# Sorted gates and tokens in 16-byte rows, results stored in halves, an earlier load of the first block, and its gate multiply on VectorE

### Which function is being tuned?

```python
state = gamma[None, :, None, None] * state + np.einsum('bhd,bhe->bhde', k[:, :, t], v[:, :, t])
y[:, :, t] = scale * np.einsum('bhd,bhde->bhe', q[:, :, t], state)      # S = 768 steps, B = 2, H = 8, D = 64

logits = x @ w_gate                                                     # x: 1536 x 512, E = 8
expert_idx = np.argmax(logits, axis=1)
gate_w = probs[np.arange(N), expert_idx]
h = np.maximum(np.einsum('ecd,edf->ecf', disp, w1), 0.0)                # F = 1024, disp: rows of x by expert
y = np.einsum('ecf,efd->ecd', h, w2)
out[i] = gate_w[i] * y[expert_idx[i], pos[i]]

h = x @ w_in                                                            # 512 -> 2048
P = a[0] + a[1] * h + a[2] * h2 + a[3] * h3
Q = 1.0 + np.abs(b[0]) * np.abs(h) + np.abs(b[1]) * h2
g = P / (Q + 1e-06)
return (g @ w_out).astype(np.float32)                                   # 2048 -> 512
```

### What was edited?

The sorted gates and token numbers become one table of 16-byte rows (gate twice, number twice), written by 12 indirect transfers, three behind the stores of the first four experts, ahead of the gather. SyncE then reads the gates out of the table with a strided transfer and writes them as a plain row again; token numbers are read strided. The result of an expert is stored in two halves with a semaphore each, and ScalarE waits for its own half only. The loads of the first block wait for the stores of the first five experts and no longer for the seventh. VectorE multiplies by the gates in GpSimd's place, in the last expert behind the last weight split and in the blocks one step before the split. The first two steps of the last layer keep their polynomial in osb and don't wait for the last store.

```diff
...
     gate_row = nc.dram_tensor("gate_row", (NTOK, 1), F32, kind="Internal").ap()
-    token_row = nc.dram_tensor("token_row", (NTOK, 1), U32, kind="Internal").ap()
+    table = nc.dram_tensor("table", (NTOK, 4), U32, kind="Internal").ap()
 
...
         gsum = sb(ctx, "gsum", [P, NT])
-        gate_all = sb(ctx, "gate_all", [P, NT])
-        token_no = sb(ctx, "token_no", [P, NT], U32)
+        rec = sb(ctx, "rec", [P, NT, 4], U32)
         token_at = sb(ctx, "token_at", [P, NT], U32)
...
         def dve_coef(e):
-            e.wait_ge(s_par, 16 * 2)
+            e.wait_ge(s_par, 16 * 3)
             e.scalar_tensor_tensor(out=coef[:, 4:6], in0=ab[:, 4:6], scalar=-1.0, in1=ab[:, 4:6], op0=ALU.mult,
...
             e.tensor_tensor(place_all[:, :], off_all[:, :], pt_all[:, :], ALU.add).then_inc(s_slot, 1)
-            e.tensor_copy(token_no[:, :], cc("token")).then_inc(s_slot, 1)
+            e.tensor_copy(rec[:, :, 2:4], cc("token")[:, :, None].to_broadcast([P, NT, 2])).then_inc(s_slot, 1)
 
...
             e.wait_ge(s_gate, 2)
-            e.reciprocal(gate_all[:, :], esum[:, :]).then_inc(s_gate, 1)
+            e.reciprocal(rec[:, :, 0:2].bitcast(F32), esum[:, :, None].to_broadcast([P, NT, 2])).then_inc(s_gate, 1)
 
...
             for t in tiles:
-                to = bass.IndirectOffsetOnAxis(ap=place_all[:, t:t + 1], axis=0)
-                e.indirect_dma_start(gate_row[:, :], to, gate_all[:, t:t + 1], None).then_inc(s_tab, 16)
-                e.indirect_dma_start(token_row[:, :], to, token_no[:, t:t + 1], None).then_inc(s_tab, 16)
+                e.indirect_dma_start(table[:, :], bass.IndirectOffsetOnAxis(ap=place_all[:, t:t + 1], axis=0),
+                                     rec[:, t, :], None).then_inc(s_tab, 16)
 
...
                 self.mm1, self.hH, self.hL, self.mm2 = (sem(f"{tag}_{n}") for n in ("mm1", "hH", "hL", "mm2"))
-                self.yl, self.ys, self.yst = (sem(f"{tag}_{n}") for n in ("yl", "ys", "yst"))
+                self.yl, self.ys = sem(f"{tag}_yl"), sem(f"{tag}_ys")
+                self.yst = [sem(f"{tag}_yst{b}") for b in range(2)]
 
...
             e = nc.gpsimd
-            e.wait_ge(s_xz, 16)
+            e.wait_ge(s_par, 16 * 3)
             for t in range(2):
...
             n = r.n
-            wait(e, r.yst, (i * 2 + par) * 16)
+            wait(e, r.yst[b], (i * 2 + par) * 16)
             e.wait_ge(r.mm2, (i * 2 + par) * 2 + (b + 1))
...
 
-        def store_y(e, r, x):
-
-            e.wait_ge(r.ys, 2 * (x + 1))
-            wait(e, r.yst, 16 * x)
+        def store_y(e, r, x, b):
+
+            e.wait_ge(r.ys, 2 * x + b + 1)
+            wait(e, r.yst[b], 16 * x)
             n, skip = (r.n, 0) if x % r.halves == 0 else (SLOTS - r.n, r.n)
...
             to = e.value_load(start_at[0:1, x // r.halves:x // r.halves + 1], min_val=0, max_val=NTOK)
-            e.dma_start(ybuf.rearrange("(j p) n -> p j n", p=P)[:, :, bass.ds(to + skip, n)], ysb[:, :, 0:n]).then_inc(r.yst, 16)
+            e.dma_start(ybuf.rearrange("(j p) n -> p j n", p=P)[:, 2 * b:2 * b + 2, bass.ds(to + skip, n)],
+                        ysb[:, 2 * b:2 * b + 2, 0:n]).then_inc(r.yst[b], 16)
+
+        def stored(e, x):
+
+            for b in range(2):
+                e.wait_ge(main.yst[b], 16 * x)
 
...
 
-        def pool_x2_ready(r, s):
-            e = nc.gpsimd
+        def dve_x2_ready(r, s):
+            e = nc.vector
             if r.each:
...
 
-        def pool_x2(bk, s):
-
-            e = nc.gpsimd
+        def dve_x2(bk, s):
+
+            e = nc.vector
             e.wait_ge(s_ga[s % 2], (x2_no(bk, s) // 2 + 1) * 32)
...
             dve_split(r, i, par, 1, 3)
+            for s in range(TB):
+                dve_x2_ready(ready, s)
             for c in range(1, WC):
...
             wait(e, s_d, n - 1)
-            if n == 0:
-                e.wait_ge(main.yst, 16 * E)
-            e.activation(pa[o][:, :], h[:, :], ACT.Identity, scale=ab[:, 3:4], bias=ab[:, 2:3]).then_inc(s_w, 1)
+            if n == 2:
+                stored(e, E)
+            e.activation(terms(n)[:, :], h[:, :], ACT.Identity, scale=ab[:, 3:4], bias=ab[:, 2:3]).then_inc(s_w, 1)
+
+        def terms(n):
+
+            return pa[n % 2] if n >= 2 else osb[:, 2 + n, :]
 
...
             e.wait_ge(s_w, 3 * n + 3)
-            e.tensor_tensor(pa[n % 2][:, :], pa[n % 2][:, :], sq[n % 2][:, :], ALU.mult).then_inc(s_p, 1)
+            e.tensor_tensor(terms(n)[:, :], terms(n)[:, :], sq[n % 2][:, :], ALU.mult).then_inc(s_p, 1)
 
...
             e.wait_ge(s_p, n + 1)
-            e.scalar_tensor_tensor(out=pa[n % 2][:, :], in0=h_bank(n)[:, :], scalar=ab[:, 1:2], in1=pa[n % 2][:, :],
+            e.scalar_tensor_tensor(out=terms(n)[:, :], in0=h_bank(n)[:, :], scalar=ab[:, 1:2], in1=terms(n)[:, :],
                                    op0=ALU.mult, op1=ALU.add).then_inc(s_hf, 1)
...
                 e.wait_ge(s_m2, outs(n - GB))
-            e.scalar_tensor_tensor(out=gH[n % GB][:, :], in0=pa[n % 2][:, :], scalar=ab[:, 0:1], in1=rc[n % 2][:, :],
+            e.scalar_tensor_tensor(out=gH[n % GB][:, :], in0=terms(n)[:, :], scalar=ab[:, 0:1], in1=rc[n % 2][:, :],
                                    op0=ALU.add, op1=ALU.mult).then_inc(s_gh, 1)
...
             e.wait_ge(s_vq, n + 1)
-            e.scalar_tensor_tensor(out=dv[:, :], in0=pa[n % 2][:, :], scalar=ab[:, 0:1], in1=dv[:, :],
+            e.scalar_tensor_tensor(out=dv[:, :], in0=terms(n)[:, :], scalar=ab[:, 0:1], in1=dv[:, :],
                                    op0=ALU.add, op1=ALU.subtract).then_inc(s_d, 1)
...
 
-        AHEAD = 8
+        AHEAD = 6
 
...
                     pool_o(bk - 1, s)
-            s = next_x2(bk, f, AHEAD - 2)
-            if s is not None:
-                pool_x2(bk + 1, s)
-
         def dve_block(bk, f):
...
                 dve_x2L(bk + 1, s)
+            s = next_x2(bk, f, AHEAD - 1)
+            if s is not None:
+                dve_x2(bk + 1, s)
 
...
                 sp_pair(main, i)
+            gates = cc("before")[0:NT, :]
+            e.wait_ge(s_tab, NT * 16)
+            e.dma_start(gates, table[:, 0].bitcast(F32).rearrange("(t p) -> t p", p=P), allow_slow_non_contiguous=True).then_inc(s_rec, 16)
+            e.wait_ge(s_rec, 16)
+            e.dma_start(gate_row.rearrange("(t p) o -> t (p o)", p=P), gates).then_inc(s_rec, 16)
+            e.wait_ge(s_rec, 32)
             e.wait_ge(main.wL[0], WC * (E - 1))
             load_win_ready(ready)
-            e.wait_ge(s_tab, 2 * NT * 16)
             e.wait_ge(main.wL[1], WC * (E - 1))
-            e.wait_ge(main.yst, 16 * (E - 1))
+            stored(e, E - 3)
             sp_x2_ready(ready)
-            e.dma_start(token_at[:, :], token_row.rearrange("(t p) o -> p (t o)", p=P),
-                        allow_slow_non_contiguous=True).then_inc(s_rec, 16)
+            e.dma_start(token_at[:, :], table[:, 2].rearrange("(t p) -> p t", p=P), allow_slow_non_contiguous=True).then_inc(s_rec, 16)
 
...
             spilled(e, n, body, redo)
-            e.wait_ge(main.yst, 16 * E)
+            stored(e, E)
             for c in range(2, 4):
...
             for x in range(3, E):
-                store_y(e, main, x - 3)
+                for b in range(2):
+                    store_y(e, main, x - 3, b)
+                if x < 7:
+                    pool_order(range((x - 3) * 3, (x - 2) * 3))
                 pool_x_gather(main, x)
-                if x < 6:
-                    pool_order(range((x - 3) * TB, (x - 2) * TB))
-            for x in range(E - 3, E - 1):
-                store_y(e, main, x)
+            for b in range(2):
+                store_y(e, main, E - 3, b)
+            store_y(e, main, E - 2, 0)
+            store_y(e, main, E - 2, 1)
+            for b in range(2):
+                store_y(e, main, E - 1, b)
             n = crowded(e)
-            for s in range(TB):
-                pool_x2_ready(ready, s)
-            store_y(e, main, E - 1)
 
             def body():
+                e.wait_ge(s_rec, (3 + KD) * 16)
                 for x in range(2):
                     pool_x_gather(spill, x)
-                e.wait_ge(s_rec, (1 + KD) * 16)
                 for x in range(2, spill.steps):
                     pool_x_gather(spill, x)
-                    store_y(e, spill, x - 2)
+                    for b in range(2):
+                        store_y(e, spill, x - 2, b)
                 for x in range(spill.steps - 2, spill.steps):
-                    store_y(e, spill, x)
-
-            def redo():
-                for s in range(TB):
-                    pool_x2_ready(again, s)
-            spilled(e, n, body, redo)
-            e.wait_ge(s_rec, 16)
+                    for b in range(2):
+                        store_y(e, spill, x, b)
+
+            spilled(e, n, body, lambda: None)
+            e.wait_ge(s_rec, 48)
             blocks(pool_block)
...
```

(14 more changed lines are left out.)

### Where does the old version spend its time?

How to read it: one execution, slowest core, us unless ns; L and a number is a source line. 1 busy time by engine, 2 the same in 40 slices (tenths; PEclk the granted TensorE clock), 3 DMA queues, 4 the chain that set the end, 5 groups by cost and what they waited for, 6 DMA issues and landing times.

```text
span 549.5 us, 8968 instructions
## 1 busy us (share of the span) xinstructions
PE 512.4 (93%) x3284; PEld 440.8 (80%) x3284; DVE 437.7 (80%) x765; ACT 317.4 (58%) x497; POOL 122.0 (22%) x125
## 2 busy tenths in 40 slices
PE   7999999999898969999778999999999999999993
PEld 5888889999798959998657888778888888888882
DVE  3578787976567746879969999999989998888882
ACT  2455546655556545577547864767565657565640
POOL 3534452054838301003302001005001002000002
PEclk9999999999989989999889999999999999999998
DMA  9999969889999999504060000002001001000001
GB/s 190 223 266 238 293 230 393 340 313 220 187 150 263 138 337 380 209 1 131 5 235 1 1 24 25 24 25 78 1 10 39 0 1 40 38 1 0 1 1 76
DMA packets 70176, 70.44 MB, mean 128 GB/s; under 512 B 42225, under 2 KB 50033, under 8 KB 70130
## 3 DMA queue, kind: packets, MB, share of 16 engines
q1 hardware_dynamic: 64978, 58.48, 39.6%
q0 software_dynamic: 4032, 11.03, 6.8%
q10 hardware_dynamic: 1120, 0.35, 0.3%
HBM read 59.86 MB, written 9.98 MB: 127 GB/s over the span
## 4 chain that ended last, share of the span: by engine, by line
PE 51%; DMA 16%; DVE 14%; issue 7%; SPq 4%; POOL 4%; ACT 3%; POOLq 1%; DVEq 0%; ACTq 0%
DMA raw<-in_moe_w_dram 9%; DMA ybuf<-ysb 5%; SPq L1709 4%; PE yrows L967 3%; PE yrows L969 3%; PE yrows L968 3%; PE up_high L969 3%; PE up_high L968 3%; PE up_high L967 3%; PE up_low L967 3%; PE up_low L969 3%; PE middle L969 3%; PE up_low L968 3%; PE middle L968 3%; PE middle L967 3%
## 5 line engine op out<-in xcount | busy, mean ns | idle before, releaser
L891 DVE TENSOR_TENSOR T<-raw,T 128x1024 fp32r<-128x1024 f32 x60 | 71.8, 1224 | 8.7 <-ACT T L885 8.7
L885 ACT ACTIVATE T<-raw 128x1024 fp32r<-128x1024 f32 x60 | 60.4, 1061 | 7.1 <-PE yrows L974 4.5
L1545 ACT ACTIVATE rc<-wa,cst 128x512 f32<-128x512 f32 x48 | 34.8, 726 | 34.1 <-DVE wa L1552 29.9
L1552 DVE SCALAR_TENSOR_TENSOR wa<-sq,coef,wa 128x512 f32<-128x512 f32 x48 | 36.9, 769 | 20.8 <-ACT wa L1533 20.5
L973 PE MATMUL up_low<-xHL,T 128*128 128x448 f32 x120 | 42.7, 405 | 10.4 <-DVE hs L1048 9.2
L1614 POOL DMA_INDIRECT out_dram<-osb,token_at x12 | 12.8, 1066 | 144.5 <-ACT osb L1602 141.8
L973 PE MATMUL middle<-hHL,T 128*128 128x448 f32 x128 | 42.2, 383 | 1.5 <-DVE hHL L1056 1.3
L967 PE MATMUL up_low<-x2H,T 128*128 128x512 f32 x96 | 38.2, 398 | 5.5 <-DVE x2L L1390 3.5
L967 PE MATMUL yrows<-T,gL 128*128 128x512 f32 x96 | 37.9, 395 | 5.2 <-DVE gL L1593 5.2
L973 PE MATMUL up_high<-xHL,T 128*128 128x448 f32 x128 | 41.1, 375 | 0.0
L973 PE MATMUL yrows<-hHL,T 128*128 128x448 f32 x128 | 40.6, 375 | 0.0
(11 more groups left out here) (207 smaller groups left out, 1411.0 us busy)
## 6 DMA issues: line engine op xcount, KB each, us to landing
raw<-in_moe_w_dram SPq DMA_DIRECT2D x14, 2048.0 KB, 20.3
raw<-in_moe_w_dram SPq DMA_DIRECT2D x8, 512.0 KB, 5.0
w_out_raw<-in_moe_w_out_dram SPq DMA_DIRECT2D x4, 1024.0 KB, 18.2
ybuf<-ysb POOLq DMA_DIRECT2D x8, 448.0 KB, 7.0
qin<-in_q_dram SPq DMA_DIRECT2D x12, 256.0 KB, 5.2
kin<-in_k_dram SPq DMA_DIRECT2D x12, 256.0 KB, 5.9
vin<-in_v_dram SPq DMA_DIRECT2D x12, 256.0 KB, 5.6
xbuf<-xt SPq DMA_DIRECT2D x12, 256.0 KB, 4.2
```

The lines of the kernel that those rows point to most:

```text
L885: e.activation(W[w][:, 0, cols], raws[par][:, w, cols], ACT.Copy).then_inc(r.wH[w], 1)
L891: e.tensor_tensor(W[w][:, 1, cols], raws[par][:, w, cols], W[w][:, 0, cols].bitcast(F32), ALU.subtract).then_inc(r.wL[w], 1)
L1545: e.activation(rc[o][:, :], wa[o][:, :], ACT.Ln, bias=cc("qeps")).then_inc(s_rc, 1)
L1552: e.scalar_tensor_tensor(out=wa[n % 2][:, :], in0=sq[n % 2][:, :], scalar=coef[:, 5:6], in1=wa[n % 2][:, :], op0=ALU.mult, op1=ALU.add).th ...
```

### How fast was the old version?

| | us |
|---|---|
| median of 3 runs | 546.42 |
| lowest and highest | 544.07 to 548.7 |
| profiled execution, own time | 551.17 |
| its span | 549.5 |
| busy in the span: TensorE (PE) | 512.4 |
| VectorE (DVE) | 437.7 |
| ScalarE (ACT) | 317.4 |
| GpSimd (POOL) | 122.0 |

### Faster or slower?

Run time went down by 3.2%.

The kernel after takes 527.38 us (median of four runs, 526.64 to 529.35), the kernel before 545.25 us in the runs beside it (541.74 to 548.7). The ratio is 0.968, with a 95% interval of 0.961 to 0.975. The forecast was 532 us, between 524 and 541.

What follows compares the result with a forecast made beforehand. TensorE was taken to bound nearly all of the kernel, idling in the two places changed: 546.4 - 7 - 8.5 = 530.9, with a little loss 532 us, 8 in 10 between 524 and 541.

Steps and rivals of the forecast that it cites:

- The prediction's 7 us: Experts, 130 to 210 us: 7 of TensorE's 10.1 idle us were counted as gained, mostly waits behind a late store of ysb.
- 3.1 of the 10.1 idle us: Experts, 130 to 210 us: idle time not counted as gained, since three scatters move to round four and weight loads stay slow.
- half as many small packets: Experts, 130 to 210 us: with both store changes, should take most waits behind the late ysb store; 7 us together.
- stores by halves: Experts, 130 to 210 us: one of three changes to take most waits behind the ysb store; 7 us together.
- stores issued ahead of the scatters: Experts, 130 to 210 us: the ysb store no longer lands late behind small scatters; part of the joint 7 us.
- forecast at 8.5 us: Change to the last layer, 250 to 290 us: slow GpSimd multiplies, store wait and low clock go, counted as 8.5 us.
- the wait for the last store: Start of the last layer: ScalarE's 5.2 us wait for the last store goes; part of the 8.5 us.
- the slow multiplies on GpSimd: Start of the last layer: two GpSimd multiplies in 6.61 us, TensorE 3.53 us late; their removal is part of 8.5 us.
- The forecast's loss of 1.1 us: Whole kernel: a little may be lost, so the sum of 530.9 us was raised to 532 us.
- VectorE's extra work: Last expert: four multiplies add 2.6 us, can delay TensorE about 1.5; blocks: eight add about 5 us, mostly under TensorE's work.
- The way to a slower end: Last expert: gate read and last scatters land late, first block's loads stall TensorE, giving about 555 us; slower by over 1%: 0.06.
- the 20 or more that were feared: Last expert: TensorE's stall of 20 us or more if the first block's loads, awaited in VectorE's line, come too late.

### Why was the prediction right, and which of its steps were not?

The kernel went from 545.25 to 527.38 us, a gain of 17.9 us, where 14.4 were forecast. The main cause has two parts, each shown by runs: the gates and token numbers are no longer scattered to packed 4-byte rows (6.3 us by itself), and TensorE no longer stands at the change from the experts to the last layer and once after it (about 10 us).

**1. The experts stopped waiting for DMA, and the reason is the layout of the table, not what the prediction said.** Before, 24 indirect transfers wrote the gate and the number of each token into two tables in DRAM whose rows are 4 bytes, side by side. While they ran, weight loads of 2 MB took 35.2 us to landing (median from 130 to 210 us) and TensorE was busy for 69.88 of 80 us at a clock of 0.96; after, 9.3 us and 78.41 us, at 1.00. With nothing changed but the table of 16-byte rows (and the two transfers that pick the gates out of it), the kernel before went from 543.83 to 537.51 us, and TensorE was busy for 78.47 us. With the two packed tables put back in the kernel after, it took 538.28 us, 10.9 us more. The same change so is worth 6.3 us in one surrounding and 10.9 in the other, and why they differ is open. The prediction's 7 us lay close to the first, in part by luck: they were taken from a trace that is 4.8 us slower than the median of its kernel, and the reason given was wrong. Nor did the loads stay slow for a while, for which it had left 3.1 of the 10.1 idle us standing: 1.59 us are left in the trace of after.

The prediction put this down to half as many small packets, to stores by halves and to stores issued ahead of the scatters. None of the three is what cleared the experts. The 16-byte rows alone do it with whole stores behind the scatters, so halves and order gave nothing that shows in TensorE's time. In the kernel with packed tables, halves and early stores, ScalarE's wait for the store (17.0 us before) is gone, but it waits 13.3 us for weights instead, and TensorE is busy for only 71.57 of 80 us. The number of packets doesn't explain it either: 24 transfers of 16 bytes a row took 528.20 us, and 24 transfers of 4 bytes a row took 528.94 us when each token had its own 16 bytes, against 538.28 us for the same 24 with the rows packed. What costs is many small writes to packed neighbours. Whether fewer such writes to a packed table would cost less was not run. Why packed neighbours are slow, the runs don't say; that several DMA engines write to the same piece of DRAM and wait for one another would fit, and was not tested.

The Trainium skill, DMA: Bandwidth & Descriptors, section Specifications, says that below 512 bytes a transfer doesn't reach line rate and the engine reads, modifies and writes. Both row sizes here lie far below that bound and fall under it alike; the runs tell them apart, at 528.20 us with 16-byte rows and 538.28 us with packed 4-byte rows, in equal number. No run here shows the reading and modifying.

**2. The change from the experts to the last layer, forecast at 8.5 us, gave about 8, and a later pause that the forecast left out about 2.** From the kernel before with the 16-byte rows alone (537.51 us) to the whole change (527.38 us) are 10.1 us; less the later pause of 1.98 us, shown below, about 8 are left, an estimate. The forecast had two parts: the wait for the last store, and the slow multiplies on GpSimd. The first is as forecast. Putting back ScalarE's wait for the last store alone costs 4.9 us: 5.60 us on ScalarE, 4.09 us on TensorE, and a clock of 0.96 instead of 1.00 from 250 to 290 us. In the second, GpSimd's speed was given more than its share: what counts first is when the rows are loaded. With GpSimd multiplying and the load early, the kernel took 529.49 us, 2.1 us above the kernel after, and TensorE stood for 1.03 us at the start of the last layer, where it was 3.53 before. Before, GpSimd itself had stood for the rows:

```profile
255.83 2.90 POOL L1360 TENSOR_TENSOR wa<-wa,osb 128x512 f32<-128x512 f32 x2 [8.59 <-DMA wa<-ybuf]
```

With VectorE multiplying and the load held back until the store of the seventh expert, it took 534.77 us, 7.4 us above. These three prices (4.9, 2.1 and 7.4 us) overlap and don't add up. The forecast left out one pause that the trace of before shows, behind the stretch that it priced:

```profile
357.83 0.50 PE L967 MATMUL up_low<-x2H,T 128*128 128x512 f32 x1 [1.98 <-DVE x2L L1422]
```

That is the start of the second block, waiting for its rows. After, the splits stand two steps earlier, the multiplies one step, and no such wait is seen. The kernel with GpSimd's multiplies and the same earlier steps has none either, so it seems to go with the steps rather than with the engine; the steps weren't changed alone. The forecast's loss of 1.1 us, taken off for safety, didn't come either.

**3. VectorE's extra work was as cheap as forecast.** The four multiplies of the last expert take 2.4 us of VectorE's line (estimated at 2.6; from 238.50 to 240.91 us), and TensorE's pauses for low parts there sum to 1.54 us (estimated at about 1.5), where one pause of 1.27 us stood before. The eight multiplies in the blocks take 0.68 us each, 5.5 us in all, and no pause of TensorE behind them is seen. Against that, VectorE gets back what GpSimd took from it: with GpSimd multiplying, a split of 1.22 us took 2.31, and four operations beside the first four products took 3.1 us more than in the kernel after, which is more than the 2.4 us of the multiplies. GpSimd made two products of the second block there from 272.65 to 275.65 us, and TensorE stood for 1.95 us behind VectorE up to 278.78 us, against 0.45 us at that place in the kernel after; that the one caused the other is argued, not shown. The Trainium skill, GPSIMD Engine Reference, section 8, says that GpSimd shares its SBUF interfaces with VectorE and contends with instructions of two SBUF inputs. The trace agrees: the split that went from 1.22 to 2.31 us reads two SBUF tiles, while the sum of a PSUM bank and an SBUF tile took 0.61 us beside GpSimd, as it does without it (0.62). The same section of the Trainium skill says too that VectorE is about twice as fast elementwise. The trace agrees: here the product takes VectorE 0.68 us in the blocks of the kernel after, and GpSimd 1.30 us, the median in the blocks of the kernel in which it multiplies.

**4. The way to a slower end is real, but didn't come about.** It was that the first block's rows land after VectorE wants them. In the kernel after they are asked for at about 219 to 223 us and wanted at 238.5. With the load held back until the store of the seventh expert, VectorE stood for 5.40 us and TensorE for 6.55, and the kernel took 534.77 us. Even then the loss was 7.4 us, and not the 20 or more that were feared. The added read and write of the gates fit in ahead: SyncE issues the store of the gates at 208.22 us.

### What carries over to other kernels?

When small scatters make big loads slow, look at how far apart their targets lie before you reduce their number: here a step of 16 bytes a token instead of 4 took 9.3 of 10.9 us away, at the same count. Before an operation is moved onto a busy engine, make its load early: an instruction whose data are late holds up all that stand behind it. Here the early load without the move was within 2.1 us of the whole change, while the move without the early load was 7.4 us short of it. And a buffer that shares memory with one still being stored can put that store on the path; two spare tiles for the first two steps were worth 4.9 us here.

### What was not expected of the hardware?

- Twenty-four indirect transfers of 128 rows of 4 bytes, beside loads of 2 MB: with targets packed 4 bytes apart, a load took 37.6 us to landing, with targets in 16-byte rows 12.1 us, and with 16 bytes written to each row 10.6 us. These are medians of two loads each, from 140 to 165 us. Other distances weren't tried.
- The DMA engines' busy share says little of what they move (130 to 210 us): 1.01 at 224 GB/s before, 0.88 at 277 GB/s with the 4-byte rows spread, 0.78 at 262 GB/s after.
- GpSimd beside VectorE on SBUF operands slows both: two products of 1.3 us each took 3.90 us, and a VectorE operation of 0.63 us took 1.71. VectorE's sums with one operand in PSUM kept their 0.61 us in the same stretch.
